# Single-tile tail loads, VectorE pairing of column sums, ten split chunks and row-half score matmuls in an attention and two-layer kernel

### What is the reference?

```python
def _attn_ref(q, k, v, tau):                      # q, k, v: (1, 6016, 256)
    qn = q / (np.linalg.norm(q, axis=1, keepdims=True) + 1e-06)
    kn = k / (np.linalg.norm(k, axis=1, keepdims=True) + 1e-06)
    s = kn.transpose(0, 2, 1) @ qn / tau          # 256 x 256
    s = s - s.max(-1, keepdims=True)
    a = np.exp(s)
    a /= a.sum(-1, keepdims=True) + 1e-09
    return v @ a

# the result, 6016 x 256, goes through two layers of width 2048
h = x @ w_in; g = h * np.clip(h + 3.0, 0.0, 6.0) / 6.0; x = g @ w_out
h = np.maximum(x @ w_in2, 0.0); out = h * h @ w_out2
```

### What does the change do?

The last chunk of two tiles is loaded as two chunks of one tile, which makes 25 chunks. Ten chunks instead of eight are split, and a split chunk's matmuls come two chunks later in TensorE's order instead of one. Before the last two tiles VectorE adds the second half of `sq_sum` to the first (a copy and an addition), so that TensorE sums one row instead of two. The last two tiles' score matmuls go by row half, and the scaling of the first half waits for that half alone. On ScalarE the splits of `w_in1` parts 0 and 1 come later.

```diff
-    sizes = [1] + [QK_TILES] * ((TILES - 1) // QK_TILES)
+    sizes = [1] + [QK_TILES] * ((TILES - 3) // QK_TILES) + [1, 1]
...
-    split_loads = [5, 7, 9, 11, 13, 15, 17, 19]
-    order = sorted(range(len(loads)), key=lambda c: c + 1.5 * (c in split_loads))
-    SUMS_AT, SPREAD_AT = len(loads) - 2, len(loads) - 1
+    split_loads = [4, 6, 7, 9, 11, 12, 14, 16, 17, 19]
+    order = sorted(range(len(loads)), key=lambda c: c + 2.5 * (c in split_loads))
+    SUMS_AT, LAST_TWO = len(loads) - 3, len(loads) - 2
...
-        norm_sq = at(102, "norm_sq", [P, 2, 2, C], F32)
+        norm_sq = at(102, "norm_sq", [P, 2, C], F32)
...
@@ TensorE
-                        for n in range(2):
-                            row = norm_sq[:, x, n, :]
-                            part = row[:, m * P:(m + 1) * P] if x == 0 else half_of(row, m)
-                            mm = nc.tensor.matmul(sums[:, 1, KC * x + m:KC * x + m + 1], part, ones[:, 0:1],
-                                                  start=(n == 0), stop=(n == 1))
+                        row = norm_sq[:, x, :]
+                        part = row[:, m * P:(m + 1) * P] if x == 0 else half_of(row, m)
+                        mm = nc.tensor.matmul(sums[:, 1, KC * x + m:KC * x + m + 1], part, ones[:, 0:1],
+                                              start=True, stop=True)
...
-            for at_, c in enumerate(order):
+            for at_, c in enumerate(order[:LAST_TWO]):
                 if at_ == SUMS_AT:
                     sum_squares()
-                if at_ == SPREAD_AT:
-                    spread_inverse()
...
+            spread_inverse()
+            for m in range(KC):
+                for c in range(LAST_TWO, len(loads)):
+                    pe.wait_ge(qk_loaded[c], 32)
+                    mm = nc.tensor.matmul(scores[:, m, 0:C], half_of(qk[c][:, 1, 0, :], m), qk[c][:, 0, 0, :],
+                                          start=False, stop=(c == len(loads) - 1))
+                    if m == KC - 1:
+                        mm.then_inc(scored, 1)
+                if m == 0:
+                    mm.then_inc(first_half_scored, 1)
...
@@ ScalarE
             nc.scalar.activation(early_exp[:, :], ones[:, 0:1], ACT.Exp)
-            split_w_in1(0)
             act.wait_ge(inv_spread, 1)
             nc.scalar.activation(inv_row[:, :], sums[:, 0, 0:C], ACT.Copy).then_inc(inv_row_ready, 1)
-            split_w_in1(1)
+            split_w_in1(0)
...
                                      ACT.Copy).then_inc(att_T_hi_ready, 1)
+            split_w_in1(1)
             split_w_in1(2)
...
@@ VectorE
-                to = sq_sum[:, :, 0:n, :] if c < len(loads) - 1 else norm_sq[:, :, :, :]
-                nc.vector.tensor_tensor(to, sq_sum[:, :, 0:n, :], sq[:, c % SQ_RING, :, 0:n, :],
-                                        ALU.add).then_inc(summed, 1)
+                if c == LAST_TWO:
+                    nc.vector.tensor_copy(norm_sq[:, :, :], sq_sum[:, :, 1, :]).then_inc(sums_paired, 1)
+                    dve.wait_ge(sums_paired, 1)
+                    nc.vector.tensor_tensor(sq_sum[:, :, 0, :], sq_sum[:, :, 0, :], norm_sq[:, :, :], ALU.add) \
+                        .then_inc(sums_paired, 1)
+                    dve.wait_ge(sums_paired, 2)
+                if c < len(loads) - 1:
+                    nc.vector.tensor_tensor(sq_sum[:, :, 0:n, :], sq_sum[:, :, 0:n, :], sq[:, c % SQ_RING, :, 0:n, :],
+                                            ALU.add).then_inc(summed, 1)
+                else:
+                    nc.vector.tensor_tensor(norm_sq[:, :, :], sq_sum[:, :, 0, :], sq[:, c % SQ_RING, :, 0, :],
+                                            ALU.add).then_inc(summed, 1)
...
-            dve.wait_ge(scored, len(loads))
             for m in range(KC):
+                if m == 0:
+                    dve.wait_ge(first_half_scored, 1)
+                else:
+                    dve.wait_ge(scored, len(loads))
                 nc.vector.scalar_tensor_tensor(out=att[:, m, :], in0=scores[:, m, 0:C],
```

More of the change, by code:

```diff
@@ L60, in rows_of @@
         return x[first:first + width(p), :].rearrange("(r t) (a c) -> a r t c", r=SQ, a=QUAD)
-    sizes = [1] + [QK_TILES] * ((TILES - 1) // QK_TILES)
+    sizes = [1] + [QK_TILES] * ((TILES - 3) // QK_TILES) + [1, 1]
     assert sum(sizes) == TILES
     loads = [(sum(sizes[:c]), n) for c, n in enumerate(sizes)]
-    split_loads = [5, 7, 9, 11, 13, 15, 17, 19]
-    order = sorted(range(len(loads)), key=lambda c: c + 1.5 * (c in split_loads))
-    SUMS_AT, SPREAD_AT = len(loads) - 2, len(loads) - 1
+    split_loads = [4, 6, 7, 9, 11, 12, 14, 16, 17, 19]
+    order = sorted(range(len(loads)), key=lambda c: c + 2.5 * (c in split_loads))
+    SUMS_AT, LAST_TWO = len(loads) - 3, len(loads) - 2
+    assert order[LAST_TWO:] == [LAST_TWO, LAST_TWO + 1]
     wo1_order = [4 * g + f for g in range(QUARTERS) for f in (2, 0, 3, 1)]
@@ L183, in build @@
         scored = sem("scored")
+        first_half_scored = sem("first_half_scored")
+        sums_paired = sem("sums_paired")
         squared = sem("squared")
@@ L485, in _ @@
                             mm = nc.tensor.matmul(scores[:, m, 0:C], half_of(kk[:, 1, j, :], m),
-                                                  qq[:, 0, j, :], start=(t + j == 0),
-                                                  stop=(t + j == TILES - 1))
+                                                  qq[:, 0, j, :], start=(t + j == 0), stop=False)
                 mm.then_inc(scored, 1)
+            spread_inverse()
[8 more added lines that the diff above has]
+                    mm.then_inc(first_half_scored, 1)
             keep_warm(WARM_SOFTMAX)
```

### What did one profiled run look like?

One profiled execution on the slowest core, in us unless ns is written; L12 is line 12 of the kernel. 1 busy time (PEld: TensorE's weight loads), 2 busy tenths in 40 slices (PEclk: granted clock), 3 DMA queues, 4 the chain that ended last, 5 costly groups with the idle time before them and its releaser, 6 DMA issues.

```text
span 1042.4 us, 13632 instructions
## 1 busy us (share of the span) xinstructions
PE 1026.3 (98%) x4640; PEld 862.6 (83%) x4640; DVE 784.5 (75%) x1199; ACT 668.7 (64%) x1125; POOL 151.7 (15%) x176
## 2 busy tenths in 40 slices
PE   9989999999999999999999999999999999999997
PEld 8867788888888888888998878888888888888996
DVE  6787877877877877877867787787787787777765
ACT  7776666756666666666767665665665665665563
POOL 4489600000000000100155620000000000000000
PEclk9999999999999999999999999999999999999999
DMA  9921100101101101111012201011003003100101
GB/s 335 261 81 41 42 10 32 41 1 41 41 1 41 36 1 41 30 41 41 1 41 82 86 1 41 1 39 43 1 1 80 1 1 81 36 1 1 41 1 36
DMA packets 71719, 46.24 MB, mean 44 GB/s; under 512 B 51425, under 2 KB 60897, under 8 KB 71649
## 3 DMA queue, kind: packets, MB, share of 16 engines
q1 hardware_dynamic: 71648, 45.36, 14.9%
HBM read 33.03 MB, written 12.32 MB: 44 GB/s over the span
## 4 chain that ended last, share of the span: by engine, by line
PE 86%; POOL 6%; DMA 3%; DVE 2%; issue 1%; SPq 1%; ACT 1%; DVEq 0%; POOLq 0%; ACTq 0%
PE acc L546 15%; PE acc L542 15%; PE acc L543 15%; PE bank_bc L519 7%; PE bank_bc L520 7%; PE bank_bc L521 7%; PE acc L485 4%; PE bank_a L520 4%; PE bank_a L521 4%; PE bank_a L519 4%; POOL wi_lo L381 2%; PE bank_e L521 2%; PE bank_e L519 2%; PE bank_e L520 2%; DMA wo_raw<-w_out_dram 1%
## 5 line engine op out<-in xcount | busy, mean ns | idle before, releaser
L946 DVE TENSOR_TENSOR gated_lo<-gated,gated_hi 128x512 fp32r<-128x512 f32 (+1 forms) x384 | 269.7, 703 | 117.1 <-ACT gated_hi L735 116.7
L542 PE MATMUL acc<-gated_hi,wo_lo 128*128 128x512 f32 (+1 forms) x768 | 296.1, 386 | 1.2 <-issue 1.1
L546 PE MATMUL acc<-gated_lo,wo_hi 128*128 128x512 f32 (+1 forms) x768 | 295.8, 385 | 0.0
L543 PE MATMUL acc<-gated_hi,wo_hi 128*128 128x512 f32 (+1 forms) x768 | 295.8, 385 | 0.0
L735 ACT ACTIVATE gated_hi<-gated 128x512 fp32r<-128x512 f32 (+1 forms) x384 | 236.1, 615 | 28.3 <-PE acc L546 26.9
L542 PEld LDWEIGHTS acc<-gated_hi,wo_lo 128*128 128x128 f32 x768 | 144.2, 188 | 29.1 <-issue 1.5
L546 PEld LDWEIGHTS acc<-gated_lo,wo_hi 128*128 128x128 f32 x768 | 144.2, 188 | 27.3 <-DVE gated_lo L946 0.4
L543 PEld LDWEIGHTS acc<-gated_hi,wo_hi 128*128 128x128 f32 x768 | 144.2, 188 | 26.7
L519 PE MATMUL bank_bc<-xs_hi,wi_hi 128*128 128x512 f32 (+1 forms) x384 | 149.0, 388 | 1.9 <-DVE bank_bc L958 1.5
L520 PE MATMUL bank_bc<-xs_lo,wi_hi 128*128 128x512 f32 (+1 forms) x384 | 148.0, 385 | 0.0
L521 PE MATMUL bank_bc<-xs_hi,wi_lo 128*128 128x512 f32 (+1 forms) x384 | 147.9, 385 | 0.0
(11 more groups left out here) (127 smaller groups left out, 1341.2 us busy)
## 6 DMA issues: line engine op xcount, KB each, us to landing
qk<-q_dram SPq DMA_DIRECT2D x23, 256.0 KB, 7.5
qk<-k_dram SPq DMA_DIRECT2D x23, 256.0 KB, 8.0
v_raw<-v_dram SPq DMA_DIRECT2D x40, 128.0 KB, 3.2
y_dram<-y_sb SPq DMA_DIRECT2D x10, 512.0 KB, 2.7
xr<-y_dram SPq DMA_DIRECT2D x10, 512.0 KB, 4.9
out_dram<-out_sb SPq DMA_DIRECT2D x40, 128.0 KB, 2.8
w_in_raw<-w_in_dram SPq DMA_DIRECT2D x4, 512.0 KB, 7.5
w_out_raw<-w_out_dram SPq DMA_DIRECT2D x1, 2048.0 KB, 8.3
```

Of the source, the lines that this page charges most:

```text
L542: nc.tensor.matmul(to, wo_lo[:, f, cols], gated_hi[:, tile, 0:n], start=(upper and g == 0), stop=False)
L543: nc.tensor.matmul(to, wo_hi[:, f, cols], gated_hi[:, tile, 0:n], start=False, stop=False)
L546: mm = nc.tensor.matmul(to, wo_hi[:, f, cols], gated_lo[:, tile, 0:n], start=False, stop=(not upper and g == GROUPS - 1))
L946: nc.vector.tensor_tensor(gated_lo[:, tile, 0:n], gated[:, tile, 0:n], gated_hi[:, tile, 0:n].bitcast(F32), ALU.subtract) \
```

### How long did it take before?

| what | value |
|---|---|
| time, median of 3 runs | 1043.76 us (1042.7 to 1046.55) |
| profiled execution, its span | 1042.4 us |
| TensorE matmul busy | 1026.3 us (98%) |
| VectorE busy | 784.5 us (75%) |
| ScalarE busy | 668.7 us (64%) |
| GpSimd busy | 151.7 us (15%) |
| TensorE busy from 4 to 48 us | 3.99 to 4.00 of every 4 us |
| TensorE busy from 60 to 64 us | 1.66 of 4 us |
| granted clock | 1.00 in every stretch up to 120 us |

### What was expected?

TensorE runs the untouched product and gating stages without gaps; the change acts in the first 63 us. Terms +1.0 - 0.6 = +0.4 us, with hidden slack allowed, gave no measurable change: 1043.7 us, range 1041.7 to 1045.5.

### Did it help?

About level: a run takes 0.38% more time than it did.

The changed kernel takes 1048.2 us (median of 8 runs, 1047.14 to 1052.22) against 1043.89 us of the kernel before in the same session. The ratio is 1.0038, with a 95% interval of 1.0025 to 1.0051: slower by about 4 us, less than half a per cent. The profiled execution is the fastest of the eight (1047.14 us, span 1045.3 us); its span is 2.9 us longer than the 1042.4 us of before.

A forecast was written before the change was run, and what follows sets the result against it.

The forecast's parts named there:

- The path up to the softmax: First 63 us, score chunks to softmax: sums near 43.8 us, ending near 44.7 us, softmax from 48.6 us, 0.4 us later.
- two more splits: Score chunks: save TensorE about 0.9 us, each costs ScalarE 1.06 us more, shifting VectorE's additions by 1.5 to 2 us.
- four half-size operations: VectorE before the column sums: a copy and three additions replace the last addition, an estimated 2.6 us together.
- the transposes of v: VectorE ahead of the scaled scores: from 45.11 us for 2.48 us; the change removes the 0.64 us wait, not these.
- The weight splits: Later splits on ScalarE: they delay GpSimd, but TensorE and GpSimd have room before 63 us; no term in the sum.
- the sum: Total for the start of the softmax: +1.0 - 0.6 = +0.4 us; with hidden slack allowed, no measurable change.
- The way to a slower end: Delayed weight splits also hold up folds and first products, adding 1.5 us: 1045.6 us; slower by over 0.5% given 0.02.

### Why was the prediction right or wrong?

The prediction was 1043.7 us, no change that can be measured, in a range of 1041.7 to 1045.5 us. Measured were 1048.2 us against 1043.89 us, a ratio of 1.0038 (1.0025 to 1.0051). The main cause is the new order of ScalarE's `w_in1` splits. It puts a GpSimd operation that reads two SBUF operands beside two VectorE operations that do the same (`xs_lo`, the low parts of the first products' operands), and these take 4.58 us instead of 2.38 us. With that order alone put into the kernel before, the ratio was 1.0028 (1.0014 to 1.0041). With the old order put back into the changed kernel, it fell from 1.0038 to 1.0016 (1.0006 to 1.0026).

- **The path up to the softmax: right in its places, in part by luck.** It was said that two more splits would delay VectorE's additions to 41.2 us and that four half-size operations of 2.6 us would make the sums ready near 43.8 us, that TensorE would wait 2 to 3 us, and that the transposes of v would keep the scaled scores at 48.6 us. The additions ended at 40.77 us and the four operations took 3.05 us, so two errors of about 0.4 us cancelled in the 43.82 us at which the sums were ready. TensorE waited 2.23 us, and the scaled scores started at 48.80 us. The two more splits were to save TensorE 0.9 us. That compared the 1.9 us from the first start to the modelled end of a plain chunk with the 1.4 us between the starts of a split one. From start to start a plain chunk took 1.72 us (40.08 to 41.80 us), which gives 0.6 us. Whatever TensorE saved went into the wait.
- **The weight splits: the step that failed.** It was said that they "delay GpSimd, but TensorE and GpSimd have room before 63 us", and the sum gave them nothing. VectorE has no room, and it makes the operands of the first products. GpSimd did part 1 of `w_in1` before 51.4 us, when VectorE had only small operations on the softmax. In the changed kernel the work of parts 1 and 2 runs without a gap from 53.11 to 58.31 us, while VectorE makes `xr` and `xs_lo`. VectorE's first `xs_lo` took 2.89 us instead of 0.68 us and ended 0.55 us behind GpSimd's operation. The first product starts at 65.17 us instead of 62.50 us, of which 2.20 us are this and 0.5 us came with the late sums.
- **The way to a slower end: the right place, too small, another path.** It was said that delayed splits might hold up the folds (TensorE's products of `w_in1` with the softmax) and the first products, for 1.5 us, giving 1045.6 us, just outside the stated range. TensorE's wait for a fold was only 0.37 us. The price lay in VectorE's own durations, which no wait shows.
- **The pause and the clock: left out.** TensorE now pauses 2.23 us for the sums and 3.81 us for the first product, where it had paused 0 and 2.34 us. At the end of the second the granted clock fell to 0.50, but TensorE's later waits shrank from 3.2 to 0.2 us. With TensorE kept busy in that pause the ratio stayed at 1.0035 (1.0024 to 1.0046), so no cost of this fall was shown, and one of up to about 2 us is not excluded. A fall behind the first pause is not hidden, as the score matmuls lead straight to the softmax. Two profiles had it. In that of the changed kernel with the old order the scaled scores began at 51.04 us, and in that with TensorE kept busy ahead of the first product at 49.97 us, instead of 48.80 us.
- **Why the median is 1 us above the profile: open.** The changed kernel's profiled execution was its fastest. A second fall of the clock is the likeliest reason, but it is argued. The mean granted clock was 0.996 in the three fastest of the eight executions (1047.14 to 1048.05 us) and 0.993 to 0.995 in the other five (1048.13 to 1052.22 us). Against it, with the new order alone in the kernel before, the two slowest of seven (1049.73 and 1050.01 us) had the highest mean, 0.997.
- **What remains.** The added split chunks and the late sums are the likeliest second cause, but not a shown one. Without the two added splits the ratio was 1.0021 (1.0010 to 1.0032), and with the old split order on ScalarE as well 1.0008 (0.9999 to 1.0016). Each of these intervals overlaps that of the kernel it is compared with, 1.0038 (1.0025 to 1.0051) and 1.0016 (1.0006 to 1.0026). Two executions of the same code also differed by 0.95 us in when the sums were ready (43.29 and 42.34 us), more than the 0.5 us that the late sums are given above. With both put back, the single tiles, the pairing and the row halves neither gained nor lost anything that can be measured.

### What carries over to other kernels?

When a change moves an operation in time, look at what the engine behind it will then run beside, not only at whether that engine has slack. Where VectorE and GpSimd both read two SBUF operands, a VectorE operation can become four times as long (2.89 us instead of 0.68 us here) without any wait in the trace, so compare the duration of the same operation before and after. Work taken off an engine that is about to wait for another is worth nothing, and the longer pause can lower TensorE's clock, as behind the waits of 2.2 and 3.8 us here.

### What was not expected of the hardware?

Two VectorE subtractions of 128x512 took 2.38 us together where GpSimd left a gap of 0.70 us ahead of its own subtraction, and 4.58 us where it left none, in two kernels alike (with and without the rest of the change). A single one without such company took 0.68 us. One that met a GpSimd subtraction ended 0.55 us behind the end of that one, however long it had to last for that, 1.77 or 2.89 us.

The clock behind a wait is not the same from one execution to the next. After the wait of 2.2 us at the sums it stayed at 1.00 in the changed kernel's profile, and stood at 0.50 in the windows from 44 to 50 us with the old order of the splits. Ahead of the first product it stayed at 1.00 through a wait of 2.34 us in the kernel before, and stood at 0.50 in the windows from 62 to 65 us behind one of 2.38 us with the old order and the old split chunks. The Trainium skill describes in "TensorE: Matmul & The Clock Gate", section "Part 1: The HAM clock gate", a clock that is passed at 1.2 GHz when the array is idle and at 2.4 GHz when it is busy. The levels of 0.50 and 1.00 in the windows, the lower one only behind a pause, agree with it.
